# An attention and expert kernel on one core: unnormalised value products, two operand buffers, and another order of TensorE's work

## The edit

The inverse row sum is no longer applied in each group. The row sums of an iteration are collected, turned by one transpose and inverted once per iteration, and the inverses go to DRAM; the dense layer multiplies its input by them on GpSimd before it splits it into high and low parts. So VectorE loses a threshold, the sum, the inverse and the normalising product of each group, and TensorE loses the four products that spread the inverses; ScalarE copies the unnormalised product out of PSUM (`copy_out`) in place of VectorE. The scale is put into the queries. The operands of the scores are double-buffered between iterations (`qst`, `khi`, `klo`), the probabilities and their transposes now have two buffers in place of three, and ScalarE copies the transposes in two units (512 and 640 columns) in place of three. TensorE's order in group g becomes: scores of tile 0, value products of g-2, scores of tile 1, all nine transposes of g-1. In the dense layer the second half of `w_out`'s high part is loaded after the attention.

The core of the diff (the loads, the constants and the dense layer's buffers are left out):

```diff
         vt = [sb1(f"vt{s}", [P, 2, 2, HD]) for s in range(2)]
-        prob = [sb1(f"prob{r}", [P, 2 * SEQ]) for r in range(3)]
-        probt = [sb1(f"probt{r}", [P, 2, NK * P]) for r in range(3)]
-        tailt = [sb1(f"tailt{r}", [P, 3 * P]) for r in range(3)]
+        prob = [sb1(f"prob{r}", [P, 2 * SEQ]) for r in range(2)]
+        probt = [sb1(f"probt{r}", [P, 2 * SEQ]) for r in range(2)]
         xpair = [sb1(f"xpair{s}", [P, SEQ]) for s in range(2)]
...
+        negmax = sb1("negmax", [P, 2, 2])
+        thr = sb1("thr", [P, 2])
+        rowsum = sb1("rowsum", [P, TILES * ITERS])
+        sum_eps, rinv = sb1("sum_eps", [P, P]), sb1("rinv", [P, P])
...
         score = [psum[:, 2 * a:2 * a + 2, 0:HALF] for a in range(2)]
-        pt = [psum[:, 4 + a, :] for a in range(2)]
-        tl, ot = psum[:, 6, :], psum[:, 7, :]
+        pt_all, ot = psum[:, 4:7, :].rearrange("p b n -> p (b n)"), psum[:, 7, :]
+        UNIT = (slice(0, NK * P), slice(NK * P, 2 * SEQ))
+        turned_sums = psum[:, 0, BANK - P:BANK]
+        assert HALF <= BANK - P and SCALE == 2.0 ** -3
...
@@ -606,53 +651,41 @@
         @block.tensor
         def _(pe):
 
-            def scores(it, g, a):
+            def scores(it, g, a, b):
 
                 s, head, t = tiles(g)[a]
                 n = TILES * it + 2 * g + a
                 if (g, a) in ((0, 0), (NK, 1)):
                     pe.wait_ge(qklo_ready[s], 2 * it + 2)
-                    pe.wait_ge(qkhi_loaded[s], 32 * it + 32)
+                    pe.wait_ge(qkhi_loaded[s], QK_PARTS * it + QK_PARTS)
                 wait(pe, prob_ready, n - 1)
                 heads = [0, 1] if head is None else [head]
                 for half in range(2):
                     o = half * HALF + (TAIL if a == 0 else 0)
-                    terms = [(h, k) for h in heads for k in (klo[s], khi[s])]
+                    terms = [(h, k) for h in heads for k in (klo[b][s], khi[b][s])]
                     for j, (h, k) in enumerate(terms):
-                        last = pe.matmul(score[a][:, half, :], q_stationary(s, h, t), k[:, h, o:o + HALF],
+                        last = pe.matmul(score[a][:, half, :], q_stationary(b, s, h, t), k[:, h, o:o + HALF],
                                          start=j == 0, stop=j == len(terms) - 1)
+                if (g, a) == SUMS_AT and not (isinstance(it, int) and it == 0):
+                    pe.wait_ge(eps_ready, it)
+                    last = pe.transpose(turned_sums, sum_eps[:, :], ident[:, :])
                 last.then_inc(scores_ready, 1)
 
-            def transposes(it, g, a):
+            def transposes(it, g, u, r):
 
                 G = GROUPS * it + g
-                pe.wait_ge(prob_ready, TILES * it + 2 * g + a + 1)
-                wait(pe, copied, 3 * (G - 1) + a + 1)
-                o = a * (SEQ + TAIL)
-                for k in range(NK):
-                    last = pe.transpose(pt[a][:, k * P:k * P + P], prob[g % 3][:, o + k * P:o + k * P + P], ident[:, :])
+                pe.wait_ge(prob_ready, 2 * G + u + 1)
+                wait(pe, copied, 2 * (G - 1) + u + 1)
+                for at, o in ([(k * P, k * P) for k in range(NK)] if u == 0 else
+                              [(NK * P + k * P, SEQ + TAIL + k * P) for k in range(NK)] + [(2 * NK * P, NK * P)]):
+                    last = pe.transpose(pt_all[:, at:at + P], prob[r][:, o:o + P], ident[:, :])
                 last.then_inc(transposed, 1)
 
-            def transposes_tail(it, g):
+            def times_v(it, g, r):
 
                 G = GROUPS * it + g
-                pe.wait_ge(rinv_ready, G + 1)
-                wait(pe, copied, 3 * G)
-                pe.transpose(tl[:, 0:P], prob[g % 3][:, NK * P:NK * P + P], ident[:, :])
-                if g == NK:
-                    for n in range(2):
-                        last = pe.transpose(tl[:, (1 + n) * P:(2 + n) * P], rinv[:, n:n + 1].to_broadcast([P, P]), ident[:, :])
-                else:
-                    for a in range(2):
-                        last = pe.matmul(tl[a * HD:a * HD + HD, P:2 * P], rinv[:, a:a + 1].to_broadcast([P, HD]), ident[:, :], start=True, stop=True)
-                last.then_inc(transposed, 1)
-
-            def times_v(it, g):
-
-                G = GROUPS * it + g
-                r = g % 3
-                pe.wait_ge(copied, 3 * G + 3)
-                wait(pe, norm_ready, G)
+                pe.wait_ge(copied, 2 * G + 2)
+                wait(pe, out_copied, G)
                 if g == 0:
                     pe.wait_ge(v_loaded[0], 48 * it + 48)
                 if g == NK:
@@ -661,12 +694,9 @@
                 def product(s, out_at, width, source, first_col):
                     for k in range(NK + 1):
                         for a in range(2):
-                            o = first_col(a)
-                            if k < NK:
-                                st, mv = vm[s][:, a, k, :], probt[r][:, source(a), k * P + o:k * P + o + width]
-                            else:
-                                st, mv = vt[s][:, a, source(a), :], tailt[r][:, o:o + width]
-                            last = pe.matmul(ot[a * HD:a * HD + HD, out_at:out_at + width], st, mv, start=k == 0, stop=k == NK)
+                            o = first_col(a) + (source(a) * NK * P + k * P if k < NK else 2 * NK * P)
+                            st = vm[s][:, a, k, :] if k < NK else vt[s][:, a, source(a), :]
+                            last = pe.matmul(ot[a * HD:a * HD + HD, out_at:out_at + width], st, probt[r][:, o:o + width], start=k == 0, stop=k == NK)
                     return last
 
                 if g != NK:
@@ -676,31 +706,34 @@
                         last = product(s, s * TAIL, TAIL, lambda a, s=s: s, lambda a: a * TAIL)
                 last.then_inc(pv_ready, 1)
 
-            def group(it, g, start):
-
-                scores(it, g, 0)
+            def group(it, g, b, start=False):
+
+                scores(it, g, 0, b)
+                if g >= 2 or not start:
+                    times_v(*before(it, g, 2), (b + g) % 2)
+                scores(it, g, 1, b)
                 if g >= 1 or not start:
-                    transposes(*before(it, g, 1), 0)
-                scores(it, g, 1)
-                if g >= 2 or not start:
-                    times_v(*before(it, g, 2))
-                if g >= 1 or not start:
-                    transposes(*before(it, g, 1), 1)
-                if g >= 1 or not start:
-                    transposes_tail(*before(it, g, 1))
+                    transposes(*before(it, g, 1), 0, (b + g + 1) % 2)
+                    transposes(*before(it, g, 1), 1, (b + g + 1) % 2)
...
@@ -896,39 +933,61 @@
         @block.scalar
         def _(act):
 
-            def exponentials(it, g, a):
+            def exponentials(it, g, a, r):
                 n = TILES * it + 2 * g + a
-                act.wait_ge(thr_ready, n + 1)
-                wait(act, transposed, 3 * (GROUPS * it + g - 2))
-                act.activation(two(prob[g % 3][:, a * SEQ:a * SEQ + SEQ]), score[a], ACT.Exp,
-                               bias=thr[:, a, 1:2], scale=SCALE).then_inc(exp_ready, 1)
-
-            def copies(it, g):
+                act.wait_ge(max_ready, n + 1)
+                wait(act, transposed, 2 * (GROUPS * it + g - 1))
+                act.activation(two(prob[r][:, a * SEQ:a * SEQ + SEQ]), score[a], ACT.Exp,
+                               bias=negmax[:, a, 0:1]).then_inc(exp_ready, 1)
+
+            def copies(it, g, r):
 
                 G = GROUPS * it + g
-                wait(act, pv_ready, G - 2)
-                for a in range(2):
-                    act.wait_ge(transposed, 3 * G + a + 1)
-                    act.activation(probt[g % 3][:, a, :], pt[a], ACT.Copy).then_inc(copied, 1)
-                act.wait_ge(transposed, 3 * G + 3)
-                w = 3 * P if g == NK else 2 * P
-                act.activation(tailt[g % 3][:, 0:w], tl[:, 0:w], ACT.Copy).then_inc(copied, 1)
-
-            def group(it, g, start):
-                exponentials(it, g, 0)
-                exponentials(it, g, 1)
+                wait(act, pv_ready, G - 1)
+                for u in range(2):
+                    act.wait_ge(transposed, 2 * G + u + 1)
+                    act.activation(probt[r][:, UNIT[u]], pt_all[:, UNIT[u]], ACT.Copy).then_inc(copied, 1)
+
+            def copy_out(it, g):
+
+                act.wait_ge(pv_ready, GROUPS * it + g + 1)
+                if g == 0:
+                    wait(act, x_stored[0], 16 * it)
+                if g == NK:
+                    wait(act, x_stored[1], 16 * it)
+                if g != NK:
+                    s, t = (0, g) if g < NK else (1, g - NK - 1)
+                    last = act.activation(xpair[s][:, t * P:t * P + P], ot[:, 0:P], ACT.Copy)
+                else:
+                    for s in range(2):
+                        last = act.activation(xpair[s][:, NK * P:SEQ], ot[:, s * TAIL:s * TAIL + TAIL], ACT.Copy)
```

(270 more changed lines are left out.)

203 lines of the change are left out of this document (114 added, 89 removed).

## The program it belongs to

```python
def _attn_ref(q, k, v, tau):                      # q, k, v: (4, 8, 576, 64) float32
    scores = scale * np.matmul(q, k.transpose(0, 1, 3, 2))
    thresh = np.max(scores, axis=-1, keepdims=True) - tau
    scores = np.where(scores >= thresh, scores, -1000000000.0)
    scores = scores - np.max(scores, axis=-1, keepdims=True)
    attn = np.exp(scores)
    attn = attn / (np.sum(attn, axis=-1, keepdims=True) + 1e-09)
    return np.matmul(attn, v).astype(np.float32)

x = attn_out.transpose(0, 2, 1, 3).reshape(2304, 512)
h = x @ w_in                                      # 512 -> 2048
x = (h - np.tanh(h)) @ w_out                      # 2048 -> 512
# then a top-1 mixture of 8 experts (512 -> 1024 -> 512, relu), each row scaled by two gates
```

## Where the time went without the edit

| | before |
|---|---|
| median of 3 executions | 1081.89 us (1081.21 to 1085.22) |
| the profiled execution | 1081.77 us, its span 1080.2 us |
| PE busy | 1019.3 us (94%) |
| DVE busy | 544.3 us (50%) |
| ACT busy | 333.7 us (31%) |
| POOL busy | 402.6 us (37%) |
| first scores of the attention, end of its last value product, end of the span | 16.0 us, 328.7 us, 1080.2 us |
| from 100 to 150 us (attention): PE, DVE, ACT busy | 48.9, 47.4, 32.6 us of 50 |
| from 400 to 600 us (dense layer): PE, DVE, ACT busy | 199.9, 79.7, 32.3 us of 200 |

### One profiled run, no edit

The page is one execution under the profiler, slowest core; times in us unless marked ns, Lnnn a source line. Parts: engine busy times, 40 slices in busy tenths (PEclk is TensorE's granted clock), DMA queues, the critical chain, the costliest instruction groups (busy, mean ns, idle before and its releaser), DMA issues.

```text
span 1080.2 us, 21853 instructions
## 1 busy us (share of the span) xinstructions
PE 1019.3 (94%) x6809; PEld 876.4 (81%) x6810; DVE 544.3 (50%) x1423; ACT 333.7 (31%) x621; POOL 402.6 (37%) x410
## 2 busy tenths in 40 slices
PE   3999999999999999999999999999399999999994
PEld 2887888878888989889899898898378888888883
DVE  3999999999995443433334424333322222323321
ACT  2666666666661111111111111211022222222220
POOL 5546355454522020020110301002677675757540
PEclk9999999999999999999999999999699999999998
DMA  7575656566425250030300300003798778787610
GB/s 218 189 240 158 201 182 202 173 192 218 149 68 148 61 155 1 5 84 1 87 2 0 87 0 18 12 1 117 264 399 311 276 243 286 244 276 255 209 47 20
DMA packets 60929, 156.53 MB, mean 145 GB/s; under 512 B 10590, under 2 KB 22878, under 8 KB 56800
## 3 DMA queue, kind: packets, MB, share of 16 engines
q1 hardware_dynamic: 34688, 74.51, 21.8%
q0 software_dynamic: 23184, 76.05, 21.5%
q10 hardware_dynamic: 3024, 5.53, 1.5%
HBM read 139.78 MB, written 17.59 MB: 146 GB/s over the span
## 4 chain that ended last, share of the span: by engine, by line
PE 81%; DVE 10%; DMA 3%; issue 2%; POOL 1%; ACT 1%; SPq 0%; DVEq 0%; POOLq 0%
PE psum L720 19%; PE psum L728 17%; PE psum L872 12%; PE psum L852 11%; PE psum L622 7%; PE psum L669 5%; PE psum L633 4%; DVE rowmax_sb L1036 4%; DVE prob L1047 4%; PE psum L862 2%; PE psum L647 1%; PE psum L787 1%; DVE thr L1041 1%; PE psum L841 1%; DMA khi<-qk 1%
## 5 line engine op out<-in xcount | busy, mean ns | idle before, releaser
L543 POOL TENSOR_TENSOR w_sb<-w_raw,w_sb 128x1024 f32 (+1 forms) x64 | 151.0, 2386 | 85.4 <-DMA w_sb<-w_experts 84.6
L1125 DVE TENSOR_TENSOR g<-psum,tanh 128x384 f32<-128x384 f32 x96 | 53.4, 557 | 232.4 <-ACT tanh L937 232.1
L903 ACT ACTIVATE prob<-psum,thr 128x576 f32<-128x576 f32 x144 | 106.8, 742 | 125.9 <-DVE thr L1041 125.9
L937 ACT ACTIVATE tanh<-psum 128x384 f32<-128x384 f32 x96 | 47.2, 492 | 292.0 <-PE psum L720 292.0
L720 PE MATMUL psum<-x_hi,win_hi 128*128 128x384 f32 x384 | 132.5, 345 | 0.9 <-DVE g L1125 0.9
L519 POOL DMA_INDIRECT routed<-rows,slot x18 | 19.2, 1066 | 295.9 <-DVE slot L1195 292.3
L720 PE MATMUL psum<-x_hi,win_lo 128*128 128x384 f32 x384 | 129.2, 336 | 0.0
L720 PE MATMUL psum<-x_lo,win_hi 128*128 128x384 f32 x384 | 128.9, 336 | 0.0
L622 PE MATMUL psum<-klo,qst 128*128 128x288 f32 x320 | 104.1, 342 | 26.3 <-POOLq L462 16.0
L852 PE MATMUL psum<-w_sb,xt_hi 128*128 x368 | 119.1, 405 | 2.3 <-DVE xt_lo L1271 2.3
L1036 DVE TENSOR_REDUCE rowmax_sb<-psum 128x1 f32<-128x576 f32 x144 | 108.7, 755 | 22.1 <-PE psum L622 22.1
(11 more groups left out here) (149 smaller groups left out, 1811.7 us busy)
## 6 DMA issues: line engine op xcount, KB each, us to landing
w_raw<-w_experts SPq DMA_DIRECT2D x64, 512.0 KB, 4.9
w_sb<-w_experts POOLq DMA_DIRECT2D x32, 1024.0 KB, 8.7
raw<-qk SPq DMA_DIRECT2D x16, 640.0 KB, 5.4
khi<-qk POOLq DMA_DIRECT2D x16, 640.0 KB, 5.4
qst<-qk POOLq DMA_DIRECT2D x16, 576.0 KB, 4.4
xr<-routed ACTq DMA_DIRECT2D x21, 257.0 KB, 5.7
raw<-qk SPq DMA_DIRECT2D x16, 288.0 KB, 4.1
x_t<-xpair SPq DMA_DIRECT2D x16, 288.0 KB, 2.2
```

The costliest lines, as they stand in the source:

```text
L543: pool.tensor_tensor(w_sb[:, columns(o + EW, CH)], raw_part[:, n * CH:n * CH + CH], w_sb[:, columns(o, CH)], ALU.subtract).then_inc(wlo_re ...
L903: act.activation(two(prob[g % 3][:, a * SEQ:a * SEQ + SEQ]), score[a], ACT.Exp, bias=thr[:, a, 1:2], scale=SCALE).then_inc(exp_ready, 1)
L1125: dve.tensor_tensor(g_sb[f % 2][:, :], hps[f % 2], tanh_sb[f % 2][:, :], ALU.subtract).then_inc(g_ready, 1)
```

## Timing with the edit

Slower: a run takes 6.2% more time than it did.

| | before | after |
|---|---|---|
| median | 1082.39 us (1081.21 to 1085.22, 4 runs) | 1150.25 us (1147.82 to 1152.61, 4 runs) |
| ratio to before | | 1.0623, 95% interval 1.0591 to 1.0654 |
| span of the profiled execution | 1080.2 us | 1147.9 us |
| attention (first scores to the first product of the dense layer) | 312.6 us | 371.8 us |
| dense layer (to its last product) | 427.0 us | 434.0 us |

A forecast was written before the change was run, and what follows sets the result against it. The prediction took a ring through three engines to bound each attention group; 47 to 54 us lost over 72 groups, less some 3 to 5 us given back, made about +46 us: 1128 us, range 1102 to 1148.

The forecast's parts named there:

- The ring and its length: Attention group: scores of tile 1, maximum, exponential, copies, value products and back take 4.97 us, about 5.0 with ScalarE's start.
- The second ring: Attention group: mask of tile 0, scores, value products, scores, maximum, threshold, mask take some 4.6 us, not setting the pace.
- The loss in the attention: Attention: a group takes 4.9 to 5.0 us in place of 4.25, so 72 groups lose 47 to 54 us.
- What the start and the stages behind give back: Outside the attention: a shorter start and an earlier load of the output weights may return some 3 to 5 us.
- The other side: Attention: no ring closes, VectorE bounds a group at about 3.6 us, 72 groups gain 47 us: 1035 us; chance of faster 0.06.

## Looking back

### Why the prediction had the cause and missed the size

The main cause is TensorE's new order. With value products between the two score tiles, every group closes a ring through three engines: scores of tile 1, their maximum on VectorE, the exponential and the copies on ScalarE, value products, scores of the next tile 1. One turn takes 5.01 us, where a usual group took 3.99 us. The attention grew from 312.6 to 371.8 us, 59 of the 68 us lost. With the order of before put back alone, the changed kernel took 1082.6 us (ratio 0.996 to before) and its usual group 3.78 us; with the new order alone, the kernel of before took 1161 us and its group 5.16 us.

**The ring and its length: right.** The prediction added five terms from the trace of before to 4.97 us. They came out one by one in the changed kernel: scores to maximum 0.84 us (forecast 0.83), maximum to exponential 0.79 (0.76), exponential to copies 0.64 (0.64), copies, copy-out and hand-over 1.50 (1.5, an estimate), value products to the next scores 1.24 (1.24); 5.01 us in all. ScalarE took its work in its program's order: the copies began only at 202.52 us, behind an exponential that they don't need, though the transposes that they read had ended at 202.03 us. The Trainium skill ("TensorE: Matmul & The Clock Gate", section "Architectural detail: the array is 16× 32×32, not 1× 128×128") says of ScalarE's and VectorE's queues that they are strictly first in, first out, and the run that moved only the copy-out agrees: ahead of the second exponential it shortened the group to 4.76 us and the attention by 12 us.

**The second ring: right in kind, short in size.** The ring of mask, scores, value products, scores, maximum, threshold and mask was put at 4.6 us. It sets the pace once the copy-out is out of the way, at 4.76 us. So the kernel had two rings within 0.25 us of each other, and shortening one alone gains little.

**The loss in the attention: the step that failed first.** The prediction set a usual group after (4.9 to 5.0 us) against an average group before (4.25 us), and multiplied the difference by 72: 47 to 54 us. An average holds the wide groups and the waits at the ends of the iterations, a usual group doesn't. Average against average it is 371.8/72 = 5.16 us against 312.6/72 = 4.34 us: 0.82 us, 59.2 us over 72 groups. Usual against usual would have been too much, 5.01 less 3.99, or 73 us: outside its usual groups the kernel of before lost 25 us and the changed one only 11 us (312.6 less 72 x 3.99, 371.8 less 72 x 5.01).

**What the start and the stages behind give back: the step that failed next, with the wrong sign, and the larger one.** Of the 22 us that the forecast of 1128 us missed, about 9 lie in the attention and 13 here. Some 3 to 5 us were to come back from a shorter start and an earlier load of the output weights. The start gave 1.1 us. The dense layer lost 7.0 us: the load of the third row block of `w_out` stood on its queue behind six loads for the second block of tokens (two for the tokens, and four that fetch the inverse row sums, which are new), TensorE waited 5.2 us, and its clock fell to half for the next products. With those loads moved behind the first row blocks the dense layer took 426.5 us, as before the change (427.0). The last 2.6 us, between the dense layer and the end, are not shown to be the change's: that stage, with the code of before, took 324.6 us in one trace and 331.1 us in another. -1.1 + 59.2 + 7.0 + 2.6 is 67.7 us, the difference of the two spans.

**The other side: right that it would not come, but too large.** Without a ring a group was put at 3.6 us and the gain at 47 us. With the order of before a usual group did fall to 3.78 us, yet the attention gained only 8.4 us (304.2 us), because the average group stayed at 4.22 us. In that kernel's trace TensorE waited once, near 62 us, 6.8 us for a load of values, and VectorE 8.1 us for the scores behind it. From the second iteration on, six or seven groups of nine take about 3.77 us; the others, which are the fifth group with twice the score products and the second and third of an iteration, take 4.0 to 4.8 us. The dense layer, which there took 433.9 us in place of 427.0, then took most of the gain back. A kernel with both the order and the loads put right was not run.

### What to carry to other kernels

When the order of one engine's work is changed, follow each piece of it through the other engines until it comes back to the same piece one iteration later, and add the times from start to start; the longest such ring is the period, whatever the busy shares say. Work that no one waits for soon, as the value products here, belongs behind the work that feeds the other engines, not in front of it. When a difference is multiplied by a count, don't set a usual pass against an average one, and ask what a slower usual pass swallows of the waits elsewhere. Look at what a moved or added load stands in front of on its queue.

### What the runs showed of the hardware

TensorE kept its full clock with a quarter of its time idle: from 200 to 250 us of the changed kernel it was busy 38.4 of 50 us, in waits of about 1 us, at a granted clock of 1.00. One wait of 5.2 us was enough to halve it. The stretches around it in the changed kernel are these (length in us, busy us and instructions of PE, PEld, DVE, ACT and POOL, then the granted clock, the DMA share and GB/s):

```profile
396.00:401.00 5.00, 5.00 (x28) 4.61 (x27) 0.00 (x0) 0.49 (x1) 0.00 (x0) 1.00 0.98 331
401.00:406.00 5.00, 0.59 (x4) 0.27 (x2) 0.35 (x1) 0.49 (x1) 0.89 (x1) 0.89 1.00 256
406.00:411.00 5.00, 4.20 (x10) 3.36 (x11) 4.62 (x9) 0.00 (x0) 0.11 (x1) 0.50 0.37 107
411.00:416.00 5.00, 5.00 (x25) 4.61 (x25) 1.91 (x4) 0.49 (x1) 0.00 (x0) 0.93 0.20 54
```

At 0.50, the level of 1.2 GHz, a 512-column product is listed with 630 ns, where 389 to 397 ns is usual, so the wait cost more than its own length: the dense layer lost 7.0 us. The Trainium skill ("TensorE: Matmul & The Clock Gate", section "Part 1: The HAM clock gate") says that an idle array falls to half its clock and that activity gives the full one back; the trace agrees, with 0.50 behind the wait, 0.93 from 411 to 416 us and 1.00 from 416 to 421 us.

The third row block of `w_out`, 256 KB, took 10.45 us to land while the 2 MB of the other half of `w_out`, issued at 391.6 us with 8.8 us to landing, came over another queue; the median of the five such loads from 385 to 412 us is 2.8 us. The loads for the second block, 1.5 MB, shared the engines as well. The Trainium skill ("DMA: Bandwidth & Descriptors", section "Issuing engines are not separate DMA queues") says that transfers started by ScalarE, SyncE or GpSimd run on the same 16 DMA engines and interleave; the trace agrees, with a DMA share of 0.98 to 1.00 from 396 to 406 us.
